# Leaky gate of the first MLP: moved from VectorE to two Relu passes on ScalarE, with a new order of the attention work beside it

**Profile.** The page is one execution under the profiler, slowest core; times in us unless marked ns, Lnnn a source line. Parts: engine busy times, 40 slices in busy tenths (PEclk is TensorE's granted clock), DMA queues, the critical chain, the costliest instruction groups (busy, mean ns, idle before and its releaser), DMA issues.

```text
span 1226.5 us, 18913 instructions
## 1 busy us (share of the span) xinstructions
PE 1201.4 (98%) x6586; PEld 1097.5 (89%) x6586; DVE 788.0 (64%) x1452; ACT 574.4 (47%) x1412; POOL 247.2 (20%) x225
## 2 busy tenths in 40 slices
PE   6899999999999999999999999999999999999998
PEld 5799999999999999999999778778888888888887
DVE  7888777777777777777655466764366744476421
ACT  6775545454554545454323444544344543444322
POOL 1687322332323232332034100000000000000000
PEclk9999999999999999999999999999999999999999
DMA  6443212212112121121111141122111122101000
GB/s 266 133 139 116 94 52 73 76 58 83 58 58 83 58 83 58 58 84 40 33 63 36 60 172 69 35 66 93 44 39 69 35 95 69 43 35 69 1 35 35
DMA packets 27596, 87.84 MB, mean 72 GB/s; under 512 B 2704, under 2 KB 6800, under 8 KB 25232
## 3 DMA queue, kind: packets, MB, share of 16 engines
q1 hardware_dynamic: 23312, 80.76, 19.5%
q10 hardware_dynamic: 4224, 6.29, 1.4%
HBM read 74.46 MB, written 12.58 MB: 71 GB/s over the span
## 4 chain that ended last, share of the span: by engine, by line
PE 88%; DVE 6%; issue 2%; DMA 2%; ACT 1%; POOL 0%; ACTq 0%; DVEq 0%; POOLq 0%
PE bank L562 15%; PE bank L564 15%; PE bank L563 15%; PE bank L568 7%; PE bank L569 7%; PE bank L570 7%; PE bank L789 5%; PE bank L790 5%; PE bank L791 5%; DMA wr<-w_ab 2%; PE bank L607 2%; PE bank L581 1%; PE bank L580 1%; DVE ws L1302 1%; PE bank L592 1%
## 5 line engine op out<-in xcount | busy, mean ns | idle before, releaser
L568 PE MATMUL bank<-yc,ws 128*128 128x512 f32 x504 | 196.5, 390 | 3.7 <-ACT u L1041 2.7
L569 PE MATMUL bank<-yc,ws 128*128 128x512 f32 x504 | 196.1, 389 | 0.0
L570 PE MATMUL bank<-yc,ws 128*128 128x512 f32 x504 | 196.1, 389 | 0.0
L1180 DVE TENSOR_SCALAR g_neg<-bank,al 128x384 f32<-128x384 f32 x128 | 79.0, 617 | 121.0 <-PE bank L564 120.9
L860 ACT ACTIVATE prob<-prob,neg_max 96x128 f32<-96x128 f32 x220 | 85.7, 391 | 110.5 <-DVE neg_max L1145 110.5
L568 PEld LDWEIGHTS bank<-yc,ws 128*128 128x128 f32 x504 | 94.6, 188 | 24.8 <-issue 3.5
L570 PEld LDWEIGHTS bank<-yc,ws 128*128 128x128 f32 x504 | 94.6, 188 | 19.9
L569 PEld LDWEIGHTS bank<-yc,ws 128*128 128x128 f32 x504 | 94.6, 188 | 19.4
L1377 DVE TENSOR_TENSOR p_split<-p_all,p_split 128x512 fp32r<-128x512 f32 x72 | 49.7, 691 | 96.7 <-ACT p_split L1055 96.6
L889 ACT ACTIVATE g_hi<-g_raw 128x384 fp32r<-128x384 f32 x128 | 67.2, 525 | 90.1 <-DVE g_raw L1185 87.5
L1012 ACT ACTIVATE ws<-wr 128x512 fp32r<-128x512 f32 x108 | 66.8, 629 | 74.0 <-PE bank L570 39.0
(11 more groups left out here) (147 smaller groups left out, 3050.7 us busy)
## 6 DMA issues: line engine op xcount, KB each, us to landing
u_raw<-units SPq DMA_DIRECT2D x53, 576.0 KB, 3.7
wr<-w_ab SPq DMA_DIRECT2D x18, 1024.0 KB, 4.7
u_early<-units SPq DMA_DIRECT2D x11, 576.0 KB, 9.2
y_dram<-y_stage ACTq DMA_DIRECT2D x8, 768.0 KB, 3.9
out<-o_stage SPq DMA_DIRECT2D x24, 256.0 KB, 2.0
w_raw<-w SPq DMA_DIRECT2D x16, 256.0 KB, 2.9
y_stage<-w SPq DMA_DIRECT2D x16, 256.0 KB, 3.1
wr<-y_dram SPq DMA_DIRECT2D x8, 512.0 KB, 4.3
```

What stands on the lines that cost most here:

```text
L568: nc.tensor.matmul(out_ap, w_hi, m_hi, start=first, stop=False, skip_group_check=True)
L569: nc.tensor.matmul(out_ap, w_hi, m_lo, start=False, stop=False, skip_group_check=True)
L570: return nc.tensor.matmul(out_ap, w_lo, m_hi, start=False, stop=True, skip_group_check=True)
L1180: nc.vector.tensor_scalar(g_neg[:, :], h_ps[:, 0:TOK], 0.0, al[:, j:j + 1], ALU.min, ALU.mult)\
```

**Starting point.**

- time, median of 3 runs: 1230.66 us (1228.31 to 1230.88)
- time of the profiled execution: 1228.31 us
- its span: 1226.5 us
- TensorE matmul busy: 1201.4 us, 98%
- VectorE busy: 788.0 us, 64%
- ScalarE busy: 574.4 us, 47%
- GpSimd busy: 247.2 us, 20%
- first pass of the gate on VectorE (L1180): 128 times, mean 617 ns
- high part of g on ScalarE (L889): 128 times, mean 525 ns
- one exponential on ScalarE (L860): 220 times, mean 391 ns
- granted TensorE clock, mean: 0.998

**Reference program.**

```python
# attention: 4 batches, 8 heads, 768 positions, head size 64, chunks of 32 queries
scores = scale * np.matmul(q_c, k_full.transpose(0, 1, 3, 2))
scores = scores - np.max(scores, axis=-1, keepdims=True)
a = np.exp(scores)
a = a / (np.sum(a, axis=-1, keepdims=True) + 1e-09)
out[:, :, c_start:c_end] = np.matmul(a, v_full)
...
# first MLP: 3072 tokens, 512 -> 2048 -> 512; alpha is between 0 and 0.3 for each channel
h = x @ w_in
g = np.maximum(h, 0.0) + alpha * np.minimum(h, 0.0)
y = g @ w_out
...
# second MLP: 512 -> 1536 -> 512
a = y @ w_a
b = y @ w_b
return (a * b @ w_out2)
```

**Modification.** VectorE's two passes over h (minimum times alpha, then maximum plus that) are replaced. ScalarE now reads h twice, writing relu(h) and relu(-h). VectorE makes g = relu(-h) * (-alpha) + relu(h) from SBUF, copies it to the high part and subtracts for the low part, the three in a row. alpha is negated once at the start. up waits for the relus and no longer for g. On ScalarE the relus stand where up of their chunk ends, ahead of the attention work of that place; at the end of a pair, `exps` of the next head now follows the two `split_x`, and on VectorE `normalise` follows them too.

```diff
--- before.py
+++ after.py
@@ -105,11 +105,11 @@
 
         pt_early = at("pt_early", GR, [P, 2, BLOCKS, 2, QB])
         g_raw = at("g_raw", GR, [P, TOK])
-        g_neg = at("g_neg", GR + 1536, [P, TOK])
+        relu_neg = at("relu_neg", GR + 1536, [P, TOK])
         g_hi = at("g_hi", GR + 3072, [P, 2, TOK], F32R)
         g_lo = at("g_lo", GR + 6144, [P, 2, TOK], F32R)
         y_stage = at("y_stage", YS, [P, KT, TOK])
-        al = at("al", YS + 6144, [P, CH1])
+        neg_al = at("neg_al", YS + 6144, [P, CH1])
 
         w_raw_more = y_stage.rearrange("p a b -> p (a b)").rearrange("p (i c) -> p i c", i=W_MORE)
 
@@ -381,7 +382,7 @@
             for u in range(EARLY):
                 sp.dma_start(u_early[:, u], units[u]).then_inc(early_loaded[u], 16)
                 if u == 1:
-                    sp.dma_start(al[:, :], alpha).then_inc(alpha_loaded, 16)
+                    sp.dma_start(neg_al[:, :], alpha).then_inc(alpha_loaded, 16)
                     load_w(0)
                     load_w(1)
             load_unit(EARLY, EARLY % 2)
@@ -641,7 +642,7 @@
 
                 n = t * CH1 + j
                 if not first_tile or j:
-                    pe.wait_ge(g_done, n)
+                    pe.wait_ge(relu_done, n)
                 if first_tile:
                     pe.wait_ge(w_lo_done, 2 * j + 1)
                 w = slot(2 * j)
@@ -799,7 +800,7 @@
                         for mat in range(2):
                             if n == 0 and k == K_M1:
                                 if mat:
-                                    pe.wait_ge(g_done, TILES * CH1)
+                                    pe.wait_ge(relu_done, TILES * CH1)
                                 open_bank(y_ps[mat], mat)
                             product(n, k, mat)
                         if n == 0 and k == K_M1:
@@ -880,13 +881,15 @@
                                                 ACT.Copy)
                 last.then_inc(x_hi_done, 1)
 
-            def hi_g(t, j, first_tile):
+            def relus(t, j, first_tile):
 
                 n = t * CH1 + j
-                act.wait_ge(g_done, n + 1)
-                if not first_tile or j >= 2:
-                    act.wait_ge(down_done, n - 1)
-                nc.scalar.activation(g_hi[:, j % 2], g_raw[:, :], ACT.Copy).then_inc(g_hi_done, 1)
+                act.wait_ge(up_done, n + 1)
+                if not (first_tile and j == 0):
+                    act.wait_ge(g_lo_done, n)
+                nc.scalar.activation(g_raw[:, :], h_ps[:, 0:TOK], ACT.Relu)
+                nc.scalar.activation(relu_neg[:, :], h_ps[:, 0:TOK], ACT.Relu, scale=-1.0)\
+                    .then_inc(relu_done, 1)
 
             def empty_y(t):
 
@@ -922,26 +925,26 @@
                     more = attention == 2 or p < PAIRS - 1
 
                     odd_loads = t * (HEADS // 2) + (p + 1)
+                    relus(t, 4 * p, first)
                     split_pt(g * 2, 0)
-                    hi_g(t, 4 * p, first)
                     weights(4 * p)
                     if p == 0 and not first:
                         empty_y(t - 1)
+                    relus(t, 4 * p + 1, first)
                     exps(g * 2 + 1, 1, prob, prob)
                     if p == 0 and not first:
                         store_y(t - 1)
                     if more:
                         hi_unit(g * 2 + 3, 2 * p + 3, odd_loads)
-                    hi_g(t, 4 * p + 1, first)
                     weights(4 * p + 1)
+                    relus(t, 4 * p + 2, first)
                     split_pt(g * 2 + 1, 1)
-                    hi_g(t, 4 * p + 2, first)
                     weights(4 * p + 2)
+                    relus(t, 4 * p + 3, first)
+                    split_x(g, 0, p, x_at)
+                    split_x(g, 1, p, x_at)
                     if more:
                         exps(g * 2 + 2, 0, prob, prob)
-                    hi_g(t, 4 * p + 3, first)
-                    split_x(g, 0, p, x_at)
-                    split_x(g, 1, p, x_at)
                     if attention == 2 or p < PAIRS - 2:
                         hi_unit(g * 2 + 4, 2 * p + 4, odd_loads)
                     weights(4 * p + 3)
@@ -1063,7 +1066,7 @@
 
             act.wait_ge(x_lo_done, UNITS)
             for j in range(CH1):
-                hi_g(TILES - 1, j, False)
+                relus(TILES - 1, j, False)
                 if j == 0:
                     empty_y(TILES - 2)
                 if j == 1:
@@ -1173,20 +1176,20 @@
                                                    ALU.subtract)
                 last.then_inc(x_lo_done, 1)
 
-            def bend(t, j, first_tile):
+            def split_g(t, j, first_tile):
 
                 n = t * CH1 + j
-                dve.wait_ge(up_done, n + 1)
-                nc.vector.tensor_scalar(g_neg[:, :], h_ps[:, 0:TOK], 0.0, al[:, j:j + 1], ALU.min, ALU.mult)\
-                    .then_inc(neg_part, 1)
-                dve.wait_ge(neg_part, n + 1)
+                dve.wait_ge(relu_done, n + 1)
+                if not first_tile or j >= 2:
+                    dve.wait_ge(down_done, n - 1)
                 if not (first_tile and j == 0):
                     dve.wait_ge(g_lo_done, n)
-                nc.vector.scalar_tensor_tensor(out=g_raw[:, :], in0=h_ps[:, 0:TOK], scalar=0.0, in1=g_neg[:, :],
-                                               op0=ALU.max, op1=ALU.add).then_inc(g_done, 1)
-
-            def lo_g(t, j):
-                dve.wait_ge(g_hi_done, t * CH1 + j + 1)
+                nc.vector.scalar_tensor_tensor(out=g_raw[:, :], in0=relu_neg[:, :], scalar=neg_al[:, j:j + 1],
+                                               in1=g_raw[:, :], op0=ALU.mult, op1=ALU.add)\
+                    .then_inc(g_done, 1)
+                dve.wait_ge(g_done, n + 1)
+                nc.vector.tensor_copy(g_hi[:, j % 2], g_raw[:, :]).then_inc(g_hi_done, 1)
+                dve.wait_ge(g_hi_done, n + 1)
                 nc.vector.tensor_tensor(g_lo[:, j % 2], g_raw[:, :], g_hi[:, j % 2].bitcast(F32), ALU.subtract)\
                     .then_inc(g_lo_done, 1)
 
@@ -1208,30 +1211,26 @@
                 for p in range(PAIRS):
                     g = (t + 1) * PAIRS + p
                     more = attention == 2 or (attention == 1 and p < PAIRS - 1)
-                    bend(t, 4 * p, first)
+                    split_g(t, 4 * p, first)
+                    if p == 0 and not first:
+                        empty_y(t - 1)
                     if attention:
                         split_pt(g * 2, 0)
                         softmax_max(g * 2 + 1, 1, half, prob)
-                    lo_g(t, 4 * p)
-                    if p == 0 and not first:
-                        empty_y(t - 1)
-                    bend(t, 4 * p + 1, first)
+                    split_g(t, 4 * p + 1, first)
                     if attention:
                         normalise(g * 2 + 1, 1)
-                    lo_g(t, 4 * p + 1)
-                    bend(t, 4 * p + 2, first)
+                    split_g(t, 4 * p + 2, first)
                     if attention:
                         split_pt(g * 2 + 1, 1)
-                    lo_g(t, 4 * p + 2)
                     if more:
                         softmax_max(g * 2 + 2, 0, half if p < PAIRS - 1 else half_after, prob)
-                    bend(t, 4 * p + 3, first)
-                    if more:
-                        normalise(g * 2 + 2, 0)
-                    lo_g(t, 4 * p + 3)
+                    split_g(t, 4 * p + 3, first)
                     if attention:
                         split_x(g, 0, p, x_at)
                         split_x(g, 1, p, x_at)
+                    if more:
+                        normalise(g * 2 + 2, 0)
 
 
             nc.vector.memset(mask[:, :, :], MASKED).then_inc(mask_filled, 1)
@@ -1267,6 +1266,8 @@
             split_x(PAIRS - 1, 1, PAIRS - 1, 0, True)
             normalise(HEADS, 0)
             dve.wait_ge(alpha_loaded, 16)
+            nc.vector.tensor_scalar(neg_al[:, :], neg_al[:, :], -1.0, None, ALU.mult).then_inc(alpha_ready, 1)
+            dve.wait_ge(alpha_ready, 1)
             tile(0, 2)
             with dve.Fori(1, TILES - 2) as t:
                 tile(t, 2)
@@ -1333,8 +1334,7 @@
                 nc.vector.tensor_tensor(wr[:, 1], wr[:, 1], wr[:, 0], ALU.subtract).then_inc(s4_summed, 1)
 
             for j in range(CH1):
-                bend(TILES - 1, j, False)
-                lo_g(TILES - 1, j)
+                split_g(TILES - 1, j, False)
                 if j == 0:
                     empty_y(TILES - 2)
                 for q, i in {2: ((0, Y_T1), (0, Y_T3)), 4: ((0, Y_T2),), 6: ((0, Y_T4),),
```

More of the change, by code:

```diff
@@ L162, in attention_mlp_kernel @@
         mask_ready = sem("mask_ready")
+        alpha_ready = sem("alpha_ready")
         w_hi_done = sem("w_hi_done")
@@ L189, in attention_mlp_kernel @@
         up_done = sem("up_done")
-        neg_part = sem("neg_part")
+        relu_done = sem("relu_done")
         g_done = sem("g_done")
```

**Effect.** Change in run time: +1.8%.

| | before | after |
|---|---|---|
| time, median | 1230.68 us | 1251.76 us (1251.04 to 1254.65, 6 runs) |
| ratio | | 1.0178, 95% interval 1.0165 to 1.0191 |
| span of the profiled execution | 1226.5 us | 1250.0 us |
| TensorE matmul busy | 1201.4 us | 1216.9 us |
| VectorE busy | 788.0 us | 816.4 us |

The change makes the kernel slower by 21.1 us. The lower rows are read from the two timelines: tile 0 begins with the first matmul of up that waits for x_lo (39.8 and 41.7 us), and every tile ends where ScalarE starts to empty its y banks (tile 0 at 129.7 and 147.8 us). Of the 23.5 us between the spans, 16.1 lie in tile 0, 2.3 in tiles 1 to 6, 2.7 in tile 7, 0.4 behind it, and 1.9 ahead of tile 0, where the two programs do the same work.

The account below looks back on a forecast made before the run. The prediction took TensorE as the bound, busy 1201.4 of 1226.5 us. It added 9.7 us of slips to 1230.7, its small tile 0 terms offsetting, for 1240.4, shaded to 1240 us; range 1232 to 1247.

Parts of the forecast that it names:

- a slip at every pair of heads: End of each pair: exponentials behind split_x delay the transposes' weight load by 0.36 us, 9.7 us over 27 pairs.
- Tile 0 may add 1 us: In tile 0, weight splits on both helpers may add 1 us; the old g_lo waits may give 1 back.
- The strongest counter-case in the forecast: At pair ends, earlier x_hi copies or exponentials overlapping them by 0.4 us remove the slip: 1228 us; faster given 0.12.
- TensorE's waits for g are about nothing: In the whole run TensorE waits only 3.2 us for g_lo and 0.4 for g_raw, so little to gain.
- down still finds g_lo early: At down in each chunk, g_lo is still ready before TensorE needs it; no loss counted.
- No switch cost between Exp and Relu: On ScalarE, alternating Exp and Relu costs no table switch, as with Exp and Copy; counted as none.

**Why the prediction was wrong.**

The forecast was 1240 us, slower by 9.3; it was slower by 21.1, at 1251.76. The direction was right, the size and above all the place were not: the forecast put its loss into a slip at every pair of heads, and 16.1 us of the measured loss lie in tile 0, the first of the eight tiles.

**Main cause.** The kernel is slower because VectorE's part of the new gate works on SBUF alone and so collides with GpSimd in tile 0, where GpSimd splits the first MLP's weights. Before, the two long gate passes on VectorE read h from PSUM and took 613 and 558 ns there, never over 619. Now the pass and the cast read SBUF, and beside GpSimd's splits of 1.3 us they take up to 1739 and 1342 ns, 1017 and 811 on average. The new order had already used up most of the time by which the probabilities were early (0.2 us in place of 2.7 at a pair of a later tile). With the passes that make the probabilities stretched as well, they arrive 3.0 us late at TensorE's transposes three times in tile 0. After these waits the granted clock drops to the half level, 1.2 GHz for 2.4. Tile 0 grew from 90.0 to 106.1 us: TensorE was idle 7.1 us longer and, for the same matmuls at a mean clock of 0.90, busy 9.1 us longer. About a third of the lost clock stands behind an earlier wait of 2.0 us that both kernels have, and is not shown to be of this cause.

Three measurements show it. With GpSimd's weight splits cut to 8 of 512 columns the changed kernel took 1233.45 us in place of 1251.76, and the kernel before took 1223.40 in place of 1229.59; tile 0 was then 4.4 us longer by the change and not 16.1. With only one operand of the gate's sum moved from SBUF to PSUM (and up waiting for g again) the changed kernel took 1240.69 us, tile 0 being 9.0 us shorter. And with the new gate alone, in the old order, tile 0 grew by 11.9 us, with the new order alone, on the old gate, by 4.6. The Trainium skill, "SBUF — State Buffer", section "Who interferes with whom", says that VectorE and GpSimd share a pair of ports under an exclusive lock, which a VectorE instruction wants when it has two SBUF inputs or runs in a two-port mode. The traces agree: every pass of VectorE that was stretched in tile 0 reads SBUF alone, and three of them, next to each other in the trace, ended 0.02 to 0.54 us behind a GpSimd instruction that had begun before them. Whether the passes with one SBUF input, the cast among them, ran in a two-port mode is in no row.

**Tile 0 may add 1 us.** This is the step that failed: the term was worth 16.1 us. It counted the weight splits on both helper engines as load, and not that the gate would change the kind of its operands. The trace of before already had the sign: the multiply of the probabilities, SBUF only, took 0.69 us or 1.37 in the steady tiles and up to 1.53 in tile 0, the passes with a PSUM operand always 0.62 and 0.56. It also took no account of the clock, which made up more than half of the 16.1.

**The exponentials now follow split_x, so the transposes slip by 0.36 us at each pair, 9.7 us in all.** This term, nearly the whole forecast, failed as well: in the changed kernel tiles 1 to 6 grew by only 2.3 us. That the total still came out slower is luck; the loss that was counted did not occur. The count began x_hi (the copies of the mix to its high part) at the end of the mix, though in the row that it used x_hi began 0.4 us later (506.75 and 506.35). With the relus ahead of it, x_hi starts 0.5 us before that end, since its first two copies need only half of the mix, and the multiply ends 0.2 us ahead of the transposes' load. The slip does occur with the old gate. With the new order alone put on it, the kernel took 1250.55 us: TensorE waited for the probabilities at all 23 pairs of tiles 1 to 6, 12.5 us in all, and these tiles grew by 17.1 us, 0.74 us for each pair; 0.36 and the 0.4 that were left out make 0.76. In its trace x_hi starts 0.4 us behind the end of the mix (504.92 and 504.52), right behind the copy to g's high part, which had waited for VectorE. With this copy put back on ScalarE in the changed kernel the slip returned, at the same 23 pairs, 19.6 us of waits, and the kernel took 1275.09 us. The strongest counter-case in the forecast named just this overlap; it priced the kernel then at 1228 us, as it left tile 0 out.

**TensorE's waits for g are about nothing, and down still finds g_lo early.** Right in tiles 0 to 6 and wrong in tile 7, which the forecast did not name and which grew by 2.7 us. In sum the waits for g_lo fell from 3.2 to 2.0 us, but the five that are left all lie there. No attention is left in this tile, but GpSimd splits operands of the second MLP, and VectorE's cast takes 1034 ns on average from 640 us on. With the cast on ScalarE the tile took 67.8 us; in every run with all three passes on VectorE it took 71.2. So these 2.7 us are the cast's.

**No switch cost between Exp and Relu.** Right: the exponential starts 0.37 us after relu_neg where they follow each other, before relu_neg's recorded end. The Trainium skill, "ScalarE: Activation LUTs", section "Table sets: the hidden batching unit", has relu in exp's set, and the trace agrees.

**Open.** Which of the stretched passes is worth what was not separated further. Without GpSimd's weight splits the change still costs 10.1 us, of which 4.4 lie in tile 0, 2.4 in tiles 1 to 6 and 2.7 in tile 7; how much of this comes from the rest of GpSimd's work was not tried. The gate alone, in the old order, lengthened tiles 1 to 6 by 6.8 us, and no run shows why. The 1.9 us ahead of tile 0 are open too: the work there is the same, and eight matmuls over u_early took 1.11 us from 21.34 us on in the profile before, but 2.02 us from 21.77 on in the one after, where the short time appears only at 29.92.

**What to carry to other kernels.**

Before a pass is moved between engines, ask where its operands will lie: a VectorE pass that loses its PSUM operand becomes one that GpSimd can stretch, and its length must then be read from the stage in which GpSimd is busy, not from the mean of the run. A wait of 2 or 3 us on a TensorE that otherwise hardly idles should be priced twice, once for itself and once for the clock that may fall behind it. And two parts of a change that look separate can each be slow alone and hide one another, so an experiment that undoes one of them must be read tile by tile: here the two added up in tile 0 and all but cancelled in tiles 1 to 6.

**What the runs showed of the hardware that had not been expected.**

- A VectorE pass over 96x4 numbers (0.17 us) took 1.22 us, and one of 0.36 us took 1.34, while GpSimd's instructions over 128x512 ran. VectorE's passes with a PSUM operand kept their length: 602 to 619 ns in 17 instances of the old gate's first pass in tile 0. GpSimd was lengthened too: one split took 1.74 us in place of 1.26 where a pass of VectorE over SBUF had begun just before it.
- The half clock after waits is not proportional to them. Three waits of 3.0 us and one of 2.0 in the changed kernel's tile 0 came with a mean clock of 0.90; with the new gate in the old order the waits there summed to more (15.4 us from 40 to 152 us, the longest 1.8) and the mean clock was 1.00. A wait of 2.0 us at the same matmuls was followed by the half level after the change (0.66 over the 10 us from 42 to 52) and not before it (1.00).
